# The first mixture by units of 416 rows of one expert, with stationary up weights

**Trace summary.** The page is one execution under the profiler, slowest core; times in us unless marked ns, Lnnn a source line. Parts: engine busy times, 40 slices in busy tenths (PEclk is TensorE's granted clock), DMA queues, the critical chain, the costliest instruction groups (busy, mean ns, idle before and its releaser), DMA issues.

```text
span 919.8 us, 16760 instructions
## 1 busy us (share of the span) xinstructions
PE 838.6 (91%) x4655; PEld 705.0 (77%) x4656; DVE 536.1 (58%) x978; ACT 372.6 (41%) x630; POOL 568.2 (62%) x383
## 2 busy tenths in 40 slices
PE   4899999999995499999999999999973889999994
PEld 4688888888884388788888888888852778888883
DVE  5888888888885545454445554544446444444551
ACT  2877778778774221322112111111443033442110
POOL 7576575765713788956426444433865877997474
PEclk8999999999998699999999999999996899999998
DMA  7643534345598566855425434434764756776322
GB/s 160 179 114 89 136 105 116 109 123 145 239 414 274 172 224 245 257 170 170 160 88 182 138 127 135 138 111 144 236 225 162 167 200 197 232 244 204 119 103 103
DMA packets 78355, 157.63 MB, mean 171 GB/s; under 512 B 27893, under 2 KB 28661, under 8 KB 75639
## 3 DMA queue, kind: packets, MB, share of 16 engines
q1 hardware_dynamic: 45318, 69.70, 24.6%
q10 hardware_dynamic: 26192, 65.54, 22.2%
q0 software_dynamic: 6816, 22.04, 7.2%
HBM read 107.92 MB, written 49.33 MB: 171 GB/s over the span
## 4 chain that ended last, share of the span: by engine, by line
PE 70%; POOL 12%; issue 6%; DVE 5%; ACT 3%; DMA 3%; SPq 0%; ACTq 0%; POOLq 0%; DVEq 0%
PE banks L1497 13%; PE banks L1499 13%; PE banks L1498 13%; POOL arena L814 6%; PE banks L1323 6%; PE banks L1345 4%; PE banks L1346 4%; POOL rows_by_slot L867 4%; PE banks L1314 3%; PE banks L1512 3%; PE banks L1315 3%; PE banks L1291 3%; PE banks L1358 2%; POOL tokens_and_shared L334 2%; PE banks L1486 2%
## 5 line engine op out<-in xcount | busy, mean ns | idle before, releaser
L814 POOL TENSOR_TENSOR arena<-raw_ring,arena 128x1024 fp32r<-128x1024 f32 x128 | 303.0, 2397 | 197.1 <-ACT arena L1009 196.3
L1009 ACT ACTIVATE arena<-raw_ring 128x1024 fp32r<-128x1024 f32 x128 | 133.5, 1058 | 405.0 <-PE banks L1499 204.5
L1497 PE MATMUL banks<-arena,split_x 128*128 x352 | 142.3, 404 | 5.3 <-DVE split_x L518 4.4
L1497 PE MATMUL banks<-arena,split_h 128*128 x352 | 142.0, 403 | 4.0 <-DVE split_h L551 3.3
L1499 PE MATMUL banks<-arena,split_x 128*128 x352 | 139.2, 396 | 0.0
L1498 PE MATMUL banks<-arena,split_x 128*128 x352 | 139.0, 395 | 0.0
L1499 PE MATMUL banks<-arena,split_h 128*128 x352 | 137.8, 392 | 0.0
L1498 PE MATMUL banks<-arena,split_h 128*128 x352 | 137.5, 391 | 0.0
L524 DVE TENSOR_SCALAR tokens_and_shared<-banks 128x512 f32<-128x512 f32 x88 | 60.6, 689 | 104.9 <-PE banks L1499 104.9
L1162 DVE TENSOR_TENSOR arena<-banks,arena 128x384 fp32r<-128x384 f32 x192 | 99.0, 543 | 20.5 <-ACT arena L937 20.5
L1156 DVE TENSOR_REDUCE top<-banks 128x1 f32<-128x768 f32 x96 | 91.1, 949 | 19.8 <-PE banks L1315 19.0
(11 more groups left out here) (206 smaller groups left out, 1391.8 us busy)
## 6 DMA issues: line engine op xcount, KB each, us to landing
raw_ring<-in_moe_w ACTq DMA_DIRECT2D x125, 512.0 KB, 3.8
tokens_and_shared<-rows_by_slot SPq DMA_DIRECT2D x38, 256.0 KB, 3.5
rows_by_slot<-arena SPq DMA_DIRECT2D x8, 1024.0 KB
raw_ring<-in_q SPq DMA_DIRECT2D x40, 192.0 KB, 3.5
raw_ring<-in_k SPq DMA_DIRECT2D x40, 192.0 KB, 4.0
results_by_slot<-tokens_and_shared SPq DMA_DIRECT2D x29, 256.0 KB
rows_by_slot<-arena SPq DMA_DIRECT2D x5, 1028.0 KB
results_by_slot<-arena SPq DMA_DIRECT2D x5, 1024.0 KB
```

The source lines that it names most:

```text
L814: gp.tensor_tensor(arena[:, lo:lo + PIECE], ring[:, slot * PIECE:(slot + 1) * PIECE], arena[:, hi:hi + PIECE].bitcast(F32), ALU.subtract). ...
L1009: act.activation(arena[:, hi:hi + PIECE], ring[:, slot * PIECE:(slot + 1) * PIECE], ACT.Copy).then_inc(w_high, 1)
L1497: pe.matmul(out_ap, left[:, 0, tile], hi, start=(b == 0), stop=False)
```

**Starting point.**

| | us |
|---|---|
| time, median of 3 runs (lowest to highest) | 923.46 (920.77 to 924.0) |
| the profiled execution's own time | 921.72 |
| its span | 919.8 |
| TensorE matmul busy (share) | 838.6 (91%) |
| TensorE weight load busy | 705.0 (77%) |
| VectorE busy | 536.1 (58%) |
| GpSimd busy | 568.2 (62%) |
| ScalarE busy | 372.6 (41%) |
| DMA moved, mean rate | 157.63 MB, 171 GB/s |

**Task.**

```python
def _moe_ref(x, w_gate, w_noise, noise, w1, w2):      # x 1536 x 512, w1 8 x 512 x 1024, w2 8 x 1024 x 512
    noisy_logits = x @ w_gate + np.log1p(np.exp(x @ w_noise)) * noise
    top2 = np.argpartition(-noisy_logits, 2, axis=1)[:, :2]
    top2_w = softmax(noisy_logits at top2)
    for e in range(E):
        for k in range(2):
            mask = top2[:, k] == e
            h = np.maximum(x[mask] @ w1[e], 0.0)
            out[mask] += top2_w[mask, k, None] * (h @ w2[e])

x = _attn_ref(q, k, v, centroids) as rows of tokens
x = _moe_ref(x, ...)
return _moe2_ref(x, ...)                              # one expert per token, other weights, the same shapes
```

**Patch.** The first mixture works in units of up to 416 rows of one expert, each in four blocks of 104 rows. The up product has the weights stationary and the 416 rows moving, so that its result already lies with the hidden channels on the partitions; VectorE takes the maximum and splits it from PSUM, and there are no transposes between the products. The down product has 104 rows stationary and 512 columns of weights moving. Each expert has a loop of its own over its units. The weights take turns in three halves of expert size; the rest of the arena holds the rows and the hidden values of a unit. The row buffer has 15 units of 416 rows where it had 32 tiles of 128, and its blanks and those of the results change with it. The first four gathers fetch one unit, four more the second, and VectorE splits the low parts of the first down weights. The late gathers have four buffers instead of six.

```diff
-BLANKS = (TILES + TILES - NT) // 4 + SPARE // 4 + NT // 4 + 3
-FIRSTS = (6, 3)
-AHEAD = max(FIRSTS)
+U = 416
+UB = 4
+R = U // UB
+UNITS = (2 * N + E * (U - 1)) // U
+LEAST_UNITS = -(-2 * N // U)
+HALF = 2 * DB * F
+WAYS = 3
+FIRSTS = (2 * UB, 3)
+AHEAD = 4
+ROW_BLANK = 1920
+ROW_BLANKS = UNITS * U * DM // P // ROW_BLANK
+RESULT_BLANK = 1664
+RESULT_BLANKS = (UNITS - -(-N // U)) * U * DM // P // RESULT_BLANK
+BLANKS = ROW_BLANKS + RESULT_BLANKS + SPARE // 4 + NT // 4 + 3
...
+        def half_place(s, e, half):
+
+            return (2 * e + half) % WAYS * HALF if s == 0 else (2 * (e % 2) + half + 1) % 4 * HALF
...
+            def split_rows(u, b):
+                dve.wait_ge(z.tile_turned, UB * u + b + 1)
+                turned = bank(b % 2, DB * R).rearrange("p (k c) -> p k c", k=DB)
+                hi, lo = (x.rearrange("p (k c) -> p k c", k=DB)[:, :, b * R:(b + 1) * R] for x in unit_x)
+                dve.tensor_copy(hi, turned).then_inc(z.x_split, 1)
+                dve.wait_ge(z.x_split, 2 * UB * u + 2 * b + 1)
+                dve.tensor_tensor(lo, turned, hi.bitcast(F32), ALU.subtract).then_inc(z.x_split, 1)
+
+            def hidden(u, f):
+                dve.wait_ge(z.h_done, FB * u + f + 2)
+                dve.tensor_scalar(unit_h(f, 0), bank(2 + f % 2, U), 0.0, None, ALU.max).then_inc(z.h_split, 1)
+                dve.wait_ge(z.h_split, 2 * FB * u + 2 * f + 5)
+                dve.scalar_tensor_tensor(out=unit_h(f, 1), in0=bank(2 + f % 2, U), scalar=0.0,
+                                         in1=unit_h(f, 0).bitcast(F32), op0=ALU.max, op1=ALU.subtract).then_inc(z.h_split, 1)
...
-            for target, width, size, start in (
-                    (rows[0][0:TILES * P], TILES * DM, 4 * DM, HEADS // 2 - 1), (rows[1][0:SPARE * P], SPARE * WIDE, 4 * WIDE, 0),
-
-                    (hidden_out[NT * P:], (TILES - NT) * DM, 4 * DM, 0),
-
-                    (out[SPARE * P:], NT * DM, 4 * DM, 0)):
-                for piece in range(start, width // size):
-                    blank(target, width, size, piece)
+            for target, size, pieces in (
+                    (rows[0][0:UNITS * U], ROW_BLANK, range(HEADS // 2 - 1, ROW_BLANKS)), (rows[1][0:SPARE * P], 4 * WIDE, range(SPARE // 4)),
+
+                    (hidden_out[-(-N // U) * U:], RESULT_BLANK, range(RESULT_BLANKS)),
+
+                    (out[SPARE * P:], 4 * DM, range(NT // 4))):
+                for piece in pieces:
+                    blank(target, size, piece)
...
-                    gp.wait_ge(st[0].y_stored, 16 * sooner + 16)
+                    for c in range(2):
+                        gp.wait_ge(st[0].y_stored[c], 8 * UB * sooner + 32)
                     gp.sem_inc(passed, 1)
-                    for p in range(PIECES // 2, PIECES):
-                        for t in range(3 * p - 3 * PIECES // 2, 3 * p - 3 * PIECES // 2 + 3):
-                            gather_results(gp, 0, t, x_tiles[:, t, :]).then_inc(gathered[t], 16)
-                        low_parts(1, 0, 0, p, p + 1)
+                    for t in range(NT):
+                        gather_results(gp, 0, t, x_tiles[:, t, :]).then_inc(gathered[t], 16)
+                    low_parts(1, 0, 0, PIECES // 2, PIECES)
...
-                    low_parts(0, 0, 0, PIECES // 2, PIECES)
                     gp.wait_ge(z.slots_ready, 1)
-                    for p in range(PIECES):
+                    for t in range(NT // 3):
+                        for c in range(2):
+                            scatter(t, c)
+                    gp.wait_ge(z.tile_turned, UB)
+                    for t in range(UB, 2 * UB):
+                        gather_first(t)
+                    gp.wait_ge(w_low, PIECES)
+                    for p in range(PIECES // 2):
                         low_parts(0, 1, 1, p, p + 1)
-                        for n in range(3 * p, 3 * p + 3):
-                            scatter(n // 2, n % 2)
+                        for t in range(NT // 3 + 2 * p, NT // 3 + 2 * p + 2):
+                            for c in range(2):
+                                scatter(t, c)
+                    low_parts(0, 1, 1, PIECES // 2)
+                    for e in range(2, E):
+                        low_parts(0, e, e)
...
+                    def unit_up(u, e):
+                        first = half_place(0, e, 0)
+                        pe.wait_ge(z.x_split, 2 * UB * u + 2 * UB)
+                        pe.wait_ge(w_low, PIECES * e + PIECES // 2)
+                        for f in range(FB):
+                            pe.wait_ge(z.h_split, 2 * FB * u + 2 * f + 2)
+                            o = bank(2 + f % 2, U)
+                            for k in range(DB):
+                                at_f = first + k * F + f * P
+                                hi, lo = arena[:, at_f:at_f + P], arena[:, at_f + DB * F:at_f + DB * F + P]
+                                x_hi, x_lo = (x[:, k * U:(k + 1) * U] for x in unit_x)
+                                pe.matmul(o, hi, x_hi, start=(k == 0), stop=False)
+                                pe.matmul(o, hi, x_lo, start=False, stop=False)
+                                mm = pe.matmul(o, lo, x_hi, start=False, stop=(k == DB - 1))
+                            mm.then_inc(z.h_done, 1)
+
+                    def unit_down(u, b, e):
+                        second = half_place(0, e, 1)
+                        if b == 0:
+                            pe.wait_ge(w_low, PIECES * e + PIECES)
+                        pe.wait_ge(z.y_copied, UB * u + b + 1)
+                        for f in range(FB):
+                            if b == 0:
+                                pe.wait_ge(z.h_split, 2 * FB * u + 2 * f + 6)
+                            at_f = second + f * DM
+                            hi, lo = arena[:, at_f:at_f + DM], arena[:, at_f + DB * F:at_f + DB * F + DM]
+                            h_hi, h_lo = (unit_h(f, part)[:, b * R:(b + 1) * R] for part in range(2))
+                            o = bank(4 + b, DM)[0:R]
+                            pe.matmul(o, h_hi, hi, start=(f == 0), stop=False)
+                            pe.matmul(o, h_hi, lo, start=False, stop=False)
+                            mm = pe.matmul(o, h_lo, hi, start=False, stop=(f == FB - 1))
+                        mm.then_inc(z.y_done, 1)
+
+                    for b in range(UB):
+                        turn_rows(0, b)
+                    for e in range(E):
+                        first, end = (pe.value_load(meta[0:1, FIRST + e + n:FIRST + e + n + 1], min_val=0, max_val=UNITS)
+                                      for n in range(2))
+                        with pe.Fori(first, end) as u:
+                            unit_up(u, e)
+                            for b in range(UB):
+                                turn_rows(u + 1, b)
+                                unit_down(u, b, e)
+                    continue
```

More of the change, by code:

```diff
@@ L126, in build @@
         h_tile = shared[:, 3600:3600 + F]
-        y_tile = shared[:, 4624:4624 + DM]
+        unit_rows = [shared[:, j * DM:(j + 1) * DM] for j in range(UB)]
+        y_rows = [shared[:, (UB + j) * DM:(UB + j + 1) * DM] for j in range(2)]
         ones = shared[:, 5136:5136 + P // 2].bitcast(BF16)
@@ L283, in __init__ @@
                 self.index_ready = sem(f"index_ready_{s}")
-                self.first_landed = [sem(f"first_landed_{s}_{t}") for t in range(FIRSTS[s])]
+                self.first_landed = [sem(f"first_landed_{s}_{t}") for t in range(FIRSTS[1] if s else UB)]
                 self.scattered = sem(f"scattered_{s}")
@@ L503, in route, with unit_work, copy_rows, first_lower @@
                 dve.sem_inc(gates_ready, 1)
-        def tile_work(dve, s, z):
-            ahead = FIRSTS[s]
-            tiles = dve.value_load(meta[0:1, COUNT:COUNT + 1], min_val=ahead + 1, max_val=LAST_TILES if s else TILES - 1)
+        def unit_work(dve, z):
+            units = dve.value_load(meta[0:1, COUNT:COUNT + 1], min_val=LEAST_UNITS, max_val=UNITS)
+            def split_rows(u, b):
[11 more added lines that the diff above has]
+                                         in1=unit_h(f, 0).bitcast(F32), op0=ALU.max, op1=ALU.subtract).then_inc(z.h_split, 1)
+            def copy_rows(v, b):
+                dve.wait_ge(z.y_done, UB * v + b + 1)
+                dve.wait_ge(z.y_stored[b % 2], 16 * (UB // 2 * v + b // 2))
+                dve.tensor_copy(y_rows[b % 2][0:R], bank(4 + b, DM)[0:R]).then_inc(z.y_copied, 1)
+            def first_lower(p):
+                hi, lo = weight_places(0, 0, p)
+                slot = p % RING
+                dve.wait_ge(w_high, p + 1)
+                dve.tensor_tensor(arena[:, lo:lo + PIECE], ring[:, slot * PIECE:(slot + 1) * PIECE],
+                                  arena[:, hi:hi + PIECE].bitcast(F32), ALU.subtract).then_inc(w_low, 1)
+            dve.sem_inc(z.y_copied, UB)
+            for b in range(UB):
+                split_rows(0, b)
+            for f in range(FB):
+                hidden(0, f)
```

(111 more changed lines are left out.)

153 lines of the change are left out of this document (100 added, 53 removed).

**Predicted.** TensorE was taken to set the pace in the first mixture. From 923.5 us, 24 us less for products, 13 more at the start and 13 more at the end gave 925.5; predicted 926 us, range 904 to 948.

**Outcome.** New time over old: 1.0047, so close to no change.

The changed kernel takes 926.52 us (median of 7 runs, 925.23 to 928.32) against 922.99 us for the kernel before in the same runs: a ratio of 1.0047, 95% interval 1.0031 to 1.0063. It is slower by 0.47%.

The account below looks back on a forecast made before the run.

Parts of the forecast that it names:

- three terms: Whole kernel: first mixture's products 24 us less, its later start 13 us more, later late gathers at its end 13 us more.
- The unit: First mixture: 96 up products, 96 down products and 16 row transposes take 18 + 22 + 1.6 = 41.7 us.
- The stretch of products: First mixture: eight units 334 us, with some 5 us for first unit and loop edges 339 us, 24 us less.
- The start: Before the first mixture: more blanks and queued weight pieces move gathers about 9 us, four gathers cost about 4: 13 us.
- The transition: After the first mixture: the last expert's rows come in four blocks in the last 22 us, delaying late gathers 13 us.
- The ninth unit: First mixture: an expert with over 416 rows would need another unit, bringing 41.7 us, about 967 us in all.

**Why the prediction was right.**

The prediction was 926 us, and 926.52 us were measured. Its three terms each went the way that was forecast: -24, +13 and +13 us were said, and -27.1, +15.6 and +16.2 us measured. The main cause of the outcome is that the products' gain of 27.1 us is given back at both ends. The largest single piece of that which a run isolates is the extra blanks, the stores that zero the larger row buffers: with the buffers cut to 9 units, and the blanks as many as before, the kernel took 915.3 us, 0.7% faster than the kernel before. That the sum came within 1 us is in part luck: each of the three terms was off by about 3 us, and the larger gain of the products made up for one of the two other misses. The result lies just inside the band of 0.5% around no change, which had been given a chance of 0.2 against 0.4 on either side.

**The unit.** The forecast was 41.7 us for a unit, from an interval scaled by 416/512. In the trace of the changed kernel the first row transposes of two successive units start at 347.60 and 389.35 us: 41.75 us. All eight experts fit into one unit each. The stretch of products took 335.4 us where 339 was forecast, because the loop edges and the first unit cost 1.4 us beyond eight times 41.75, not the 5 us allowed for them.

**The start.** The forecast was that about 9 MB more of blanks (8.5 MB by the sizes of the buffers) fill the DMA for 21 us longer, that the first weight pieces stand behind them, and that GpSimd splits four of them before it gathers: 9 us, and 4 us for four blocks. In the changed kernel the DMA is full until 315 us, where before its share had fallen to 0.71 between 285 and 295 us. The gathers start at 316.82 us instead of 305.40, 11.4 us later; the other 4.2 us of the start lie between the first gather and the first product, where four blocks are gathered, turned and split. With the blanks as many as before the first product came 11.5 us earlier and the end 11.2 us. One part of the reason was too narrow: it named the weight pieces. When they were sent ahead of the results' blanks, the splits came early, but the gathers waited 18.5 us for the token rows, and the kernel took 930.1 us. In the changed kernel too the token rows had landed only at about 316.0 us, so that the splits held the gathers by less than 1 us more. The extra bytes cost the time, not the place of one transfer among them.

**The transition.** Here the size was nearly right by luck, and the reason was the step that failed. Between the mixtures GpSimd fetches a token's two results, in twelve early gathers and then twelve late ones; they are scaled and added for the second router, which ends with the ranks, each token's place among those of its expert. The prediction said that the late gathers start later because the last expert's rows come in four blocks in the last 22 us. With those waits taken away alone (the first eight late gathers fetched the early results again), the first late gather started at 662.0 us instead of 661.9, and the ranks of the second router came at 704.3 us instead of 704.8, all but unchanged. GpSimd had other work in front: four splits of the second mixture's weights, 9.5 us behind a wait of 5.4 us. With three of the splits on VectorE the first late gather came at 656.6 us, the ranks at 700.5 us, and the kernel took 923.1 us, 3.4 us less. Only then did a block's store hold the gather. With the same splits on VectorE and the waits gone as well, the ranks came at 699.3 us; with short splits on GpSimd and the waits gone, at 698.1 us. So the queue accounts for about 4 us, the blocks for 1 to 2 us more behind it.

What remains of the 16.2 us, about 10 us, is argued from the traces and not shown by a run. The traces divide the 16.2 us so: the early gathers start 2.8 us earlier than before although the products end 11.5 us earlier, 8.7 us; from the first early gather to the first late one it is 29.8 us instead of 24.2, 5.5 us; from there to the ranks 2.0 us more. The kernel before, on GpSimd:

```profile
612.61 9.47 POOL L814 TENSOR_TENSOR arena<-raw_ring,arena 128x1024 fp32r<-128x1024 f32 x4 [21.41 <-ACT arena L1009]
634.93 0.98 POOL L334 DMA_INDIRECT tokens_and_shared<-results_by_slot,slot_i  x1 [12.86 <-DMA results_by_slot<-tokens_and_shared]
...
659.17 0.96 POOL L334 DMA_INDIRECT tokens_and_shared<-results_by_slot,slot_i  x1 [0.16 <-issue]
```

The 5.5 us, most of which went when the splits moved to VectorE (4.3 us), are the wait for ScalarE and part of the change: before, the four splits stood between the early gathers, and now they stand behind all twelve, where ScalarE scales the gathered rows before it writes the high parts that they need. The 8.7 us are tied to the second-last expert. Before, GpSimd had finished the first splits for the second mixture by 622 us and stood idle for 12.9 us until the results were stored. Now a half of the arena comes free for them only when the down product of the second-last expert is done, at about 621 us, so that the same 9.5 us run from 622.5 to 632 us, and the early gathers follow at 632.1 us without a wait. In both traces the second router starts only when ScalarE has scaled the eighth late tile, at 677.1 us before and 681.5 us after, and the ranks follow 23.0 and 23.3 us later; in the traces of the other six runs it is 22.9 to 23.8 us. That stretch did not shrink with the products.

The ninth unit, named as the strongest way to a slower end, did not occur.

**What to carry to other kernels.**

When a stage gets shorter, look at what feeds its start and what is chained to its end before adding up the products: here 27 us of products became a loss of 0.5%, because larger buffers brought more zeroing into a DMA that was already full, and because work on another engine stayed tied to events that didn't move. Count what a larger buffer adds to the blanks: nine units were enough for this input, the fifteen are for the worst routing. Its bytes are on the path when the queue behind them carries the next stage's inputs, and reordering the queue only moves the wait. And before a wait is blamed on the transfer that it names, see whether the waiting engine had reached it: GpSimd's late gathers had their blocks ready when its queue came to them.

**What the runs showed of the hardware.**

A long queue of transfers also slows the engine that issues into it. Before, the issue of one blank of the results took 1.25 us (at most 1.27); with more blanks queued it took up to 5.15 us. Behind the blanks one of three weight pieces took 12.4 us to issue in the kernel before and 13.7 us in the changed one; with the weight pieces sent ahead of the results' blanks none took over 1.5 us, and three token stores behind the blanks took 1.7, 11.1 and 13.1 us instead, against 3.3 us at most in the changed kernel and 1.34 us in the kernel before. SyncE's own time then adds to what it sends last: the last token store went out at 288.9 us before, at 299.2 and 299.3 us in the two others.

The recorded length of a weight load is no interval: in the attention of the kernel before, 156 loads with a mean of 192 ns cover 18.5 us, 0.12 us each, so their records overlap. In the up products the weight loads are shown busy for 9.91 of 10 us (335 to 345 us, granted clock 1.00, the level of 2.4 GHz), 187 ns each, as if they set the pace; the interval of 0.188 us is within 2% of what 416 of 512 columns make of the 0.228 us seen with 512. Whether the loads or the columns set that interval can't be told apart by these runs.

In the first unit the up products were issued every 0.35 us until 331 us and every 0.19 us after; TensorE had been nearly idle from 295 to 321 us, where the granted clock was 0.50, the level of 1.2 GHz. The up products of the first unit took 20.2 us, where 96 intervals of 0.188 us make 18.0.
